# Local attention stage of a fused transformer block: the order of its twelve steps regrouped into cycles of two, with a third probability buffer

## The edit

TensorE's loop goes in cycles of two steps: scores of both, transpositions of both of the cycle before, x transpositions of the two before that, value products of both. The programs of ScalarE, VectorE and the DMA queue are put in an order of two steps each as well, at the start and the end of the stage too, and the probabilities get three buffers in place of two, in the same memory. The operations and their sizes are the same.

```diff
+P_RING = 3
+CYCLES = NT // 2
...
+        probs_l = probs[:].rearrange("p s k -> p (s k)")[:, 0:P_RING * PAIRS * KEYS].rearrange(
+            "p (s k) -> p s k", s=P_RING)
...
-                for step in range(NT + 3):
-                    if step < NT:
-                        t, s = step, step % Q_RING
-                        if t >= Q_RING:
-
-                            sp.wait_ge(scores_done, b * NT + (t - Q_RING + 1))
-                        for par in range(2):
-                            h0 = D * par
-                            sp.dma_start(q_bd[h0:h0 + D, s, :, QT * par:QT * par + QT],
-                                         q_tiles[b, t, par]).then_inc(q_loaded[s], 16)
-                    if 1 <= step <= 3:
-
-                        if step == 1 and b > 0:
-                            sp.wait_ge(qk_done, b * 2 * GQK)
-                        for p in ((0,), (1,), (2, 3))[step - 1]:
-                            sp.dma_start(vT[:, p, :], v_cols[b, p]).then_inc(vcols_loaded[p], 16)
-                    if step >= 3:
-                        t, s = step - 3, (step - 3) % V_RING
-                        if t >= V_RING:
-
-                            sp.wait_ge(local_pv_done, b * NT + (t - V_RING + 1))
-                        sp.dma_start(v_win[0:WK, s, :, :], v_rows[b, QT * t:QT * t + WK, :]
-                                     ).then_inc(vwin_loaded[s], 16)
+
+                def queries(t):
+                    s = t % Q_RING
+                    if t >= Q_RING:
+
+                        sp.wait_ge(scores_done, b * NT + (t - Q_RING + 1))
+                    for par in range(2):
+                        h0 = D * par
+                        sp.dma_start(q_bd[h0:h0 + D, s, :, QT * par:QT * par + QT],
+                                     q_tiles[b, t, par]).then_inc(q_loaded[s], 16)
+
+                def values(t):
+                    s = t % V_RING
+                    if t >= V_RING:
+
+                        sp.wait_ge(local_pv_done, b * NT + (t - V_RING + 1))
+                    sp.dma_start(v_win[0:WK, s, :, :], v_rows[b, QT * t:QT * t + WK, :]).then_inc(vwin_loaded[s], 16)
+
+                queries(0)
+                for t in range(1, Q_RING):
+                    queries(t)
+
+                    if t == 1 and b > 0:
+                        sp.wait_ge(qk_done, b * 2 * GQK)
+                    for p in ((0,), (1,), (2, 3))[t - 1]:
+                        sp.dma_start(vT[:, p, :], v_cols[b, p]).then_inc(vcols_loaded[p], 16)
+                for t in range(V_RING):
+                    values(t)
+                for j in range(CYCLES):
+                    for t in (2 * j + Q_RING, 2 * j + Q_RING + 1):
+                        if t < NT:
+                            queries(t)
+                    for t in (2 * j - 2 + V_RING, 2 * j - 1 + V_RING):
+                        if V_RING <= t < NT:
+                            values(t)
...
 
             def local_exp(b, t):
                 act.wait_ge(row_max_made, b * NT + (t + 1))
-                if t >= 2:
-                    act.wait_ge(probsT_done, b * NT + (t - 1))
+                if t >= P_RING:
+                    act.wait_ge(probsT_done, b * NT + (t - P_RING + 1))
                 for p in range(PAIRS):
-                    last = nc.scalar.activation(probs[:, t % 2, KEYS * p:KEYS * p + KEYS],
+                    last = nc.scalar.activation(probs_l[:, t % P_RING, KEYS * p:KEYS * p + KEYS],
                                                 bank(t % 2, KEYS * p, KEYS * p + KEYS), ACT.Exp,
                                                 bias=neg_row_max[:, t % 2, p:p + 1])
                 last.then_inc(probs_ready, 1)
...
                 nc.scalar.activation(out_block(n), bank(acc_bank(tile, c)), copy).then_inc(copied, 1)
 
             for b in range(B):
-                for step in range(NT + 6):
-                    if 0 <= step - 6 < NT:
-                        x_high(b, step - 6)
-                    if b > 0 and step in (3, 4):
-                        y_high(b - 1, step - 2)
-                    if 3 <= step < 3 + V_RING and not (b > 0 and step == 3):
-                        summary_rows(b, step - 3)
-                    if 0 <= step - 2 < NT and not (b > 0 and step == 2):
-                        local_evacuate(b, step - 2)
-                    if step < NT and not (b > 0 and step < 3):
-                        local_exp(b, step)
+                if b == 0:
+                    local_exp(b, 0)
+                    local_exp(b, 1)
+                    local_evacuate(b, 0)
+                    local_exp(b, 2)
+                    local_evacuate(b, 1)
+                    summary_rows(b, 0)
+                    summary_rows(b, 1)
+                    local_exp(b, 3)
+                    summary_rows(b, 2)
+                else:
+                    y_high(b - 1, 1)
+                    local_evacuate(b, 1)
+                    summary_rows(b, 1)
+                    local_exp(b, 3)
+                    summary_rows(b, 2)
+                    y_high(b - 1, 2)
+                for j in range(2, CYCLES + 2):
+                    if j < CYCLES:
+                        local_exp(b, 2 * j)
+                    if j <= CYCLES:
+                        local_evacuate(b, 2 * j - 2)
+                        local_evacuate(b, 2 * j - 1)
+                    if j < CYCLES:
+                        local_exp(b, 2 * j + 1)
+                    x_high(b, 2 * j - 4)
+                    x_high(b, 2 * j - 3)
                 q_high(b, 0)
                 q_high(b, 1)
                 act.wait_ge(gate_shifted, b + 1)
...
             first_keys(0, 0)
             first_keys(0, 1)
             for b in range(B):
-                for step in range(NT + 6):
-                    if step == 0 and b == 0:
-                        value_sums(b, 0)
-                    if step < NT and not (b > 0 and step < 3):
-                        local_max(b, step)
-                    if b > 0 and step in (3, 4):
-                        y_low(b - 1, step - 2)
-                    if 0 <= step - 4 < NT:
-                        local_sums(b, step - 4)
-                    if step + 2 < NT and not (b > 0 and step < 2):
-                        key_window(b, step + 2)
-                    if 0 <= step - 4 < NT:
-                        local_norm(b, step - 4)
-                    if 0 <= step - 6 < NT:
-                        x_low(b, step - 6)
-                    if step < 3 and b == 0:
-                        value_sums(b, step + 1)
-                    if step >= NT + 1:
-                        expert_values(b, step - NT - 1)
+                if b == 0:
+                    value_sums(b, 0)
+                    local_max(b, 0)
+                    key_window(b, 2)
+                    value_sums(b, 1)
+                    local_max(b, 1)
+                    key_window(b, 3)
+                    value_sums(b, 2)
+                    local_max(b, 2)
+                    key_window(b, 4)
+                    value_sums(b, 3)
+                    local_max(b, 3)
+                    key_window(b, 5)
+                else:
+                    key_window(b, 4)
+                    y_low(b - 1, 1)
+                    local_max(b, 3)
+                    key_window(b, 5)
+                    y_low(b - 1, 2)
+                for j in range(2, CYCLES + 2):
+                    local_sums(b, 2 * j - 4)
+                    local_sums(b, 2 * j - 3)
+                    local_norm(b, 2 * j - 4)
+                    local_norm(b, 2 * j - 3)
+                    if j < CYCLES:
+                        local_max(b, 2 * j)
+                    if j >= 3:
+                        x_low(b, 2 * j - 6)
+                        x_low(b, 2 * j - 5)
+                    if j < CYCLES:
+                        local_max(b, 2 * j + 1)
+                    for t in (2 * j + 2, 2 * j + 3):
+                        if t < NT:
+                            key_window(b, t)
+                    if j == CYCLES:
+                        expert_values(b, 0)
+                expert_values(b, 1)
+                expert_values(b, 2)
+                x_low(b, NT - 2)
+                x_low(b, NT - 1)
+                expert_values(b, 3)
+                expert_values(b, 4)
                 expert_values(b, NI - 1)
                 q_low(b, 0)
                 q_low(b, 1)
...
                     pe.wait_ge(g_lo_made, b * 2)
                 for p in range(PAIRS):
                     last = nc.tensor.transpose(bank(2 + t % 2, P * p, P * p + P)[0:KEYS, :],
-                                               probs[:, t % 2, KEYS * p:KEYS * p + KEYS], ident[:])
+                                               probs_l[:, t % P_RING, KEYS * p:KEYS * p + KEYS], ident[:])
                 last.then_inc(probsT_done, 1)
 
             def local_values(b, t):
                 s = t % V_RING
                 pe.wait_ge(vwin_loaded[s], b * (16 * NT // V_RING) + 16 * (t // V_RING + 1))
```

(60 more changed lines are left out.)

## The program it belongs to

```python
def _attn_ref(q, k, v):                     # (2, 8, 768, 64), block 32, window 16
    k_sum = k.reshape(B, H, nb, block, D).max(axis=3)
    v_sum = v.reshape(B, H, nb, block, D).mean(axis=3)
    scores_l = scale * np.matmul(q, k.transpose(0, 1, 3, 2))
    mask_l = np.abs(pos[:, None] - pos[None, :]) < window
    scores_s = scale * np.einsum('bhsd,bhnd->bhsn', q, k_sum) + np.log(block)
    scores_all = concat([where(mask_l, scores_l, -1e9), scores_s])
    a = exp(scores_all - max(scores_all));  a = a / (sum(a) + 1e-09)
    return np.matmul(a, concat([v, v_sum]))
# then x = _moe_ref(x): logits, top-2 gate, per expert q, k, v, causal attention, wo
# then _moe2_ref(x): u = x + mixing; out = u + relu(u @ w_ch1) @ w_ch2
```

## Baseline

| | |
|---|---|
| median of three runs | 450.16 us |
| the profiled execution's own time | 449.95 us |
| its span in the profile | 448.2 us |
| TensorE (PE) busy | 432.2 us (96%), 3292 instructions |
| VectorE (DVE) busy | 185.6 us (41%) |
| ScalarE (ACT) busy | 164.9 us (37%) |
| chain that ended last, by engine | PE 89%, ACT 4%, DVE 3%, DMA 1% |
| 26 to 41 us (first batch's local stage) | PE 15.00, DVE 11.93, ACT 11.15, POOL 11.75 us of 15 |
| one local step, 28.33 to 30.84 us in the chain | 2.51 us |
| granted TensorE clock, all slices | 1.00 of full speed |

### Its profile

The page is one execution under the profiler, slowest core; times in us unless marked ns, Lnnn a source line. Parts: engine busy times, 40 slices in busy tenths (PEclk is TensorE's granted clock), DMA queues, the critical chain, the costliest instruction groups (busy, mean ns, idle before and its releaser), DMA issues.

```text
span 448.2 us, 8017 instructions
## 1 busy us (share of the span) xinstructions
PE 432.2 (96%) x3292; PEld 368.7 (82%) x3292; DVE 185.6 (41%) x418; ACT 164.9 (37%) x358; POOL 68.5 (15%) x69
## 2 busy tenths in 40 slices
PE   0999999999899999999999999999999999999997
PEld 0788988889789988989888888888888888888885
DVE  6677468884576367542342442210111111111110
ACT  1586137774874248762222222231111113111112
POOL 4386300000001406101533330000000000000000
PEclk9999999999999999999999999999999999999999
DMA  8985027702346045000243210001000002000002
GB/s 250 254 222 152 3 70 228 197 2 62 76 123 225 2 120 163 2 3 1 74 138 133 79 47 2 0 29 66 0 1 0 0 1 94 1 0 0 1 0 94
DMA packets 25348, 32.68 MB, mean 73 GB/s; under 512 B 14720, under 2 KB 14736, under 8 KB 25312
## 3 DMA queue, kind: packets, MB, share of 16 engines
q1 hardware_dynamic: 24656, 29.57, 22.9%
q0 software_dynamic: 656, 2.60, 2.1%
HBM read 25.87 MB, written 3.15 MB: 65 GB/s over the span
## 4 chain that ended last, share of the span: by engine, by line
PE 89%; ACT 4%; DVE 3%; DMA 1%; SPq 1%; issue 0%; DVEq 0%; ACTq 0%
PE ps L950 21%; PE ps L951 21%; PE ps L949 21%; PE ps L1022 5%; PE ps L904 4%; PE ps L1003 4%; PE ps L931 3%; PE ps L988 2%; PE ps L917 2%; PE ps L943 2%; PE ps L990 2%; ACT probs L514 2%; DMA vT<-in_v_cols 1%; PE ps L1030 1%; SPq L310 1%; DVE neg_max L752 1%
## 5 line engine op out<-in xcount | busy, mean ns | idle before, releaser
L800 DVE SCALAR_TENSOR_TENSOR h_lo<-ps,h_hi 128x512 fp32r<-128x512 f32 x48 | 33.2, 692 | 142.3 <-ACT h_hi L553 141.5
L553 ACT ACTIVATE h_hi<-ps 128x512 fp32r<-128x512 f32 x48 | 28.7, 597 | 145.3 <-PE ps L951 145.0
L951 PE MATMUL ps<-h_hi,w2b_lo 128*128 128x512 f32 x156 | 61.4, 394 | 0.0
L950 PE MATMUL ps<-h_lo,w2b_hi 128*128 128x512 f32 x156 | 61.3, 393 | 0.0
L949 PE MATMUL ps<-h_hi,w2b_hi 128*128 128x512 f32 x156 | 60.7, 389 | 0.0
L950 PE MATMUL ps<-y_lo,wf_hi 128*128 128x512 f32 x96 | 38.1, 397 | 0.0
L949 PE MATMUL ps<-y_hi,wf_hi 128*128 128x512 f32 x96 | 38.0, 396 | 0.0
L904 PE MATMUL ps<-k_win,q_bd 128*128 128x120 f32 x192 | 27.9, 292 | 10.4 <-DVE k_win L648 10.4
L951 PE MATMUL ps<-y_hi,wf_lo 128*128 128x512 f32 x96 | 38.0, 395 | 0.0
L950 PEld LDWEIGHTS ps<-h_lo,w2b_hi 128*128 128x128 f32 x156 | 29.3, 188 | 7.2
L949 PEld LDWEIGHTS ps<-h_hi,w2b_hi 128*128 128x128 f32 x156 | 29.3, 188 | 7.0
(11 more groups left out here) (135 smaller groups left out, 852.1 us busy)
## 6 DMA issues: line engine op xcount, KB each, us to landing
v_win<-in_v_rows SPq DMA_DIRECT2D x24, 195.0 KB, 3.2
stage<-in_w_up SPq DMA_DIRECT2D x8, 512.0 KB, 3.9
w_stage<-in_w_down SPq DMA_DIRECT2D x16, 256.0 KB, 4.1
kT<-in_k_cols SPq DMA_DIRECT2D x8, 400.0 KB, 5.6
q_bd<-in_q_tiles SPq DMA_DIRECT2D x48, 64.0 KB, 4.0
vT<-in_v_cols SPq DMA_DIRECT2D x8, 384.0 KB, 5.5
q_b<-q_a SPq DMA_DIRECT2D x16, 192.0 KB, 3.2
out_t<-out_sb SPq DMA_DIRECT2D x11, 256.0 KB, 2.0
```

Source lines behind the costliest of these rows:

```text
L553: nc.scalar.activation(h_hi[:, n % 2, :], bank(4 + n % 2), ACT.Relu).then_inc(h_hi_made, 1)
L800: nc.vector.scalar_tensor_tensor(h_lo[:, n % 2, :], bank(4 + n % 2), 0.0, h_hi[:, n % 2, :], ALU.max, ALU.subtract).then_inc(h_ready, 1)
L950: mm(out, w_hi, x_lo, start=False, stop=False, skip_group_check=True)
L951: return mm(out, w_lo, x_hi, start=False, stop=stop, skip_group_check=True)
```

## A guess before measuring

The prediction took TensorE to bound the local stage before the change, and a loop of waits through VectorE and ScalarE after it. With 2.3 us gained and 2.0 lost, about 0.3 net, it gave 449.8 us, range 447.5 to 451.9.

## On the chip

The edit hardly moved the run time (+0.43%).

The changed kernel takes 452.44 us (median of 12 runs, 450.98 to 454.76), the kernel before beside it 450.59 us (median of 12, 449.54 to 451.03). The ratio is 1.0043, 95% interval 1.003 to 1.0055: slower by 1.9 us. The profiled execution took 453.46 us, its span is 451.6 us.

A forecast was written before the change was run, and what follows sets the result against it.

The forecast's parts named there:

- A steady cycle shrinks from 5.02 to about 4.85 us: Local stage, steady two-step cycle: 5.02 us falls to an estimated 4.85, gaining 0.17 us each, 1.0 over six.
- The forecast's terms for that loop: Local stage: sums, reciprocals, normalisations 1.45 us, maximum 0.66, exponentials 1.11, evacuations 0.5 + 0.6, last products 0.6; estimated 4.85.
- The cost of going into and out of the narrow value products: TensorE, local stage: about 0.26 us, paid once for two steps, so a cycle could shrink to 4.76 us.
- The start of the second batch loses 2.0 us: Last split of y delays normalisations, maximum, exponentials and evacuation; fourth value products end near 125.1 us, not 123.1.
- the 1.5 us that cycles and ends were to give: Local stage, both batches: six steady cycles gain 1.0 us and the two ends of the stage 0.5 together.
- The first batch gains 1.55 us: First batch: some 0.8 us at its start, as values of two steps run at once, and 0.75 from cycles and ends.
- The strongest counter-case: Loop of waits 0.2 to 0.3 us longer, cycles 5.1 us, TensorE idle in both batches: 451.7 us; slower 0.30.

## Looking back

### Why the prediction was wrong

The changed kernel takes 452.44 us against 450.59, slower by 0.43%. The forecast was 449.8 us, a range of 447.5 to 451.9, with 2.3 us gained and 2.0 lost.

Two steps of it failed. The first batch was to gain 1.55 us, but with the regrouping there alone the kernel was only 0.3 us faster than before, which is not clear of the noise. And the clock had no term: TensorE was taken to run at full speed behind the wait that was forecast at the start of the second batch, but the profiled execution ran at half speed there for about 3.4 us, and 5 of 12 executions show a lower mean clock, which adds about 0.7 us to the mean time. The loss at the start of the second batch itself was foreseen.

The main cause of the slower time: at the start of the second batch the row maximum of step 4 stands, in VectorE's program, behind the last split of the expert layer's result and two normalisations. TensorE waits 1.8 us for what hangs on it, and behind the gap its clock can fall to half speed: in the changed kernel's profile it did, and of the three kernels that have the gap 18 of 35 executions show a lower mean clock. Putting that one maximum ahead of the split took the kernel from 452.44 to 450.11 us, 0.55 us under the kernel before beside it (450.66; ratio 0.9986, interval 0.9975 to 0.9996). Cycles of two steps in the second batch alone gave 452.50 us, in the first alone 450.35.

Point by point:

- **A steady cycle shrinks from 5.02 to about 4.85 us.** Right in its mechanism and nearly in size. TensorE's own work was to take 4.76 us, and took 4.77 in a cycle without a wait; the loop through VectorE and ScalarE was to set the pace, and did, at 4.89 us. The forecast's terms for that loop (1.45, 0.66, 1.11, 0.5, 0.6 and 0.6) add up to 4.92 and not to the 4.85 that it states, so by its own terms six cycles gain 0.6 us and not 1.0. The cost of going into and out of the narrow value products is paid once for two steps: four x transpositions take 0.44 us, where two took 0.37, and 1.08 us for the first scores stands beside 0.88 for the second. TensorEngine Tiling (Array Packing) of the Trainium skill, Key Properties, says "Mode switching requires drain"; the extra 0.2 us at that boundary agrees with it, though no trace shows what the engine does in that time.
- **The start of the second batch loses 2.0 us.** Right in its place and its chain (split of y, normalisations, maximum, exponentials, evacuation): the gap is 1.81 us. The value products of the first four steps were to end near 125.1 us; where the clock stayed full, with cycles in the second batch alone, they ended at 125.09. Set against what the cycles win back, the forecast meant about 1.25 us net for the second batch (2.0 less half of the 1.5 us that cycles and ends were to give); at full clock the trace with cycles in the second batch alone shows 1.59.
- **Left out: the clock.** The sum took TensorE to run at full speed behind the gap. In the changed kernel's profile it ran at 1.2 GHz for about 3.4 us after having worked in 2.60 of 4.50 us, which cost 1.6 us. A mean clock under 0.998 came in 5 of 12 executions of the changed kernel (median 453.46 us against 452.06 for the rest), in none of 34 of the kernel before.
- **The first batch gains 1.55 us** (0.8 at its start, 0.75 as its half of the 1.5 us from cycles and ends). This is the term that missed most. With cycles in the first batch alone the kernel took 450.35 us against 450.66: 0.3 us, not clear of noise. Within the stage the gain is there: from the first value products to the projections behind the stage the trace of the kernel before needs 32.32 us, that with cycles in the first batch alone 31.62, the changed kernel's 31.63. These two have a wait of 0.49 and 0.34 us inside; two more traces with cycles there, without such a wait, need 31.11 and 31.13. So the stage gained 0.7 to 1.2 us of the 1.55. But the first value products start later, at 20.82 and 21.14 us against 20.05, as the last value columns land later: in all six traces they start 4.1 to 4.2 us after these have landed. At the end of the stage the four traces with cycles in the first batch stand at 52.10 to 52.77 us, the two without at 52.22 and 52.37.

The load behind the last point, in the chain of waits with cycles in the first batch alone:

```profile
9.50 7.16 DMA vT<-in_v_cols
```

And with single steps in the first batch (cycles in the second only):

```profile
9.46 5.85 DMA vT<-in_v_cols
```

The four traces with cycles in the first batch have 7.16 to 7.97 us here, the two without 5.85 and 6.52. With the loads put back in their old order it was still 7.36 us, so the new order of the loads isn't the reason. Whether the difference is chance or an effect of the change was not tested and stays open.

The strongest counter-case named was a steady cycle of 5.1 us from a longer loop of waits. That isn't what happened: steady cycles took 4.89 us in both batches. The slower outcome came from the start of the second batch and from a gain of the first batch that did not reach the end.

Together, as estimates from these runs: the forecast net was -0.3 us. The first batch gave 1.25 us less than forecast (0.3 for 1.55), the second cost 0.35 us more at full clock (1.6 for 1.25), and the clock added 0.7 us (the changed kernel's mean over all runs is 452.6 us, over the seven without a fall 451.85). That makes +2.0 us; measured are +1.85.

### What to carry to other kernels

When a steady loop is regrouped, cost its start and end for every place where it is woven with other work, not only the steady cycle: here the cycle won 0.13 us, and the place of one row maximum at one start lost 2.3, the clock's share in it included. With that one moved, the regrouping was 0.55 us faster than the kernel before. As each engine runs its program in order, put the operation that the longest chain hangs on ahead of work that waits for something else. In this kernel a gap on TensorE is to be priced with the risk that the matmuls behind it run at half speed, and the mean clock of all runs shows that better than one profile.

### What the runs showed of the hardware that was not expected

- Half speed followed waits of which none was longer than 1.8 us: in the changed kernel's profile TensorE had work in 2.79 us of 116 to 120 and 2.60 us of 120 to 124.5, and ran at 1.2 GHz behind that for about 3.4 us. In the kernel with the earlier maximum, idle times of 0.5 and 1.0 us were followed by a mean clock of 0.58 from 118.4 to 122.5 us. The kernel before has waits of 0.5 and 0.6 us at the same place, and none of its 34 executions has a mean clock under 0.999. The same program fell in some executions and not in others: with the loads in their old order, and with cycles in the second batch alone, the profiled executions had work in 2.59 and 2.60 us of the same 4.5 and kept the full clock.
- The surcharge for leaving the narrow value products falls on whatever comes next: 0.15 us on the x transpositions before, 0.20 us on the scores after (1.08 against 0.88), 0.15 us on the transpositions where those come next at the end of the stage (1.02 for eight against 0.87).
